# A gated linear-attention kernel with two feed-forward layers: units of one chunk of two batches, vector work moved behind the scores, fewer and larger loads, narrower second block

### What is the reference?

```python
q, k, v, alpha: (4 batches, 8 heads, 768 tokens, 48)
for t in range(S):
    state = alpha[:, :, t, :, None] * state + einsum('bhd,bhe->bhde', k[:, :, t], v[:, :, t])
    y[:, :, t] = einsum('bhd,bhde->bhe', q[:, :, t], state)
x = y as (3072 tokens, 384)
h = x @ w_in1;  x = (h * sigmoid(1.702 * h)) @ w_out1      # w_in1: 384 x 2048
h = x @ w_in2;  out = (h - tanh(h)) @ w_out2
```

### Which lines change?

- A unit is now one chunk of the eight heads of two batches instead of two chunks of one batch; the count of units and items stays. `attn_out` and `hidden` hold tokens in that order, and the last stores put each block back to its two batches. Items of the last chunk (4 of 48) make no keys and no state.
- Alpha, queries and keys are loaded with two DMAs each (before, the queries took eight). The loads write the rows between the heads too, so five memsets go and the first loads wait for nothing; the first queries and keys are issued by ScalarE. Alpha has a load of its own, issued for two units ahead. The weights of layer one come in four pieces a side, not eight.
- VectorE does the scores first, then the states, then steps for the units ahead (`ahead`), in two parts. The products of unit 1 come before the first scores.
- In the outputs TensorE takes the state's part first and the values' part last. K4 is first in GpSimd's chain. GpSimd makes the low parts of 24 weight slices, VectorE of the other eight.
- The blocks are 256, 256, 512 ... tokens, and the first 13 of the 43 items come every five half steps (an `up` or a `down`), the others every four.

```diff
-CP = SEQ // (2 * C)
-UNITS = BATCH * CP
+CHUNKS = SEQ // C
+UNITS = BATCH // 2 * CHUNKS
 ITEMS = 2 * UNITS
 
 P = 128
 KC = DM // P
 NF = FF // P
 TB = 512
-WIDTHS = [256, 384, 384, 512, 512, 512, 512]
+WIDTHS = [256, 256, 512, 512, 512, 512, 512]
 L1B = len(WIDTHS)
 L2B = TOK // TB
 FIRST = [sum(WIDTHS[:t]) for t in range(L1B)]
 LEAD = 5
-SHARE = [6, 8, 8, 8, 8, 5, 0]
...
-def gaps():
-
-    scores_at, outputs_at, j = {}, {}, LEAD
-    for T in range(L1B):
-        for n in range(SHARE[T]):
-            scores_at[T * NF + 2 * n] = j
-            outputs_at[T * NF + 2 * n + 1] = j
-            j += 1
-    assert j == ITEMS
+def visits():
+
+    scores_at, outputs_at = {}, {}
+    for j in range(LEAD, ITEMS):
+        i = j - LEAD
+        at, later = (5 * i, 4) if i < 13 else (66 + 4 * (i - 13), 3)
+        scores_at[at] = outputs_at[at + later] = j
...
+        def load_rows(eng, dst, src, U, done):
+
+            bb, ch = divmod(U, CHUNKS)
+            rows = src[bb * SL * PD:(bb + 1) * SL * PD, ch * C:(ch + 1) * C].rearrange("(s r) t -> r s t", s=SL)
+            eng.dma_start(dst[0:HS], rows[0:HS]).then_inc(done, 16)
+            eng.dma_start(dst[HS:PX], rows[D:PD]).then_inc(done, 16)
+
+        def load_q(eng, U):
+            load_rows(eng, R1[U % 2][:, :, R1W - C:R1W], qT, U, q_loaded[U % 2])
+
+        def load_k(eng, U):
+            load_rows(eng, K1[U % 2][:].rearrange("p (s t) -> p s t", s=SL), kT, U, k_loaded[U % 2])
+
         def last_unit(T):
-            return -(-(FIRST[T] + WIDTHS[T]) // (2 * C)) - 1
+            return (FIRST[T] + WIDTHS[T]) // (2 * C) - 1
...
+            def load_alpha(U):
+                if U:
                     sp.wait_ge(t_step, (U - 1) * T_STEPS + T_AL)
                     sp.wait_ge(q_step, (U - 1) * Q_STEPS + Q_AL)
+                load_rows(sp, AL[:].rearrange("p (s t) -> p s t", s=SL), aT, U, al_loaded)
+
+            def load_qk(U):
                 if U >= 2:
                     sp.wait_ge(z_done, 2 * U - 2)
-                for hd in range(2):
-                    sp.dma_start(AL[head_rows(hd), :].rearrange("d (p t) -> d p t", p=QP), of(aT, hd)
-                                 ).then_inc(qa_loaded[u], 16)
-                for hd in range(2):
-                    for p in range(QP):
-                        sp.dma_start(R1[u][head_rows(hd), 2 * p:2 * p + 2, R1W - C:R1W],
-                                     of(qT, hd)[:, p, :].rearrange("d (c t) -> d c t", c=2)).then_inc(qa_loaded[u], 16)
-                for hd in range(2):
-                    sp.dma_start(K1[u][head_rows(hd), :].rearrange("d (p t) -> d p t", p=QP), of(kT, hd)
...
-            load_qka(0)
+            load_alpha(0)
             load_v(0)
             for hd in range(2):
                 sp.dma_start(IDN[head_rows(hd), :], ident[hd * D:(hd + 1) * D, hd * D:(hd + 1) * D]
                              ).then_inc(consts_loaded, 16)
             sp.dma_start(MASK[:], masks).then_inc(mask_loaded, 16)
             load_w(0)
-            load_qka(1)
+            load_alpha(1)
+            load_qk(1)
             load_v(1)
-            for g in (1, 2, 3):
-                load_w(g)
+            load_w(1)
+            load_alpha(2)
             stored = 0
             for U in range(1, UNITS + 1):
                 if U + 1 < UNITS:
-                    load_qka(U + 1)
+                    load_qk(U + 1)
                     load_v(U + 1)
-                if U == 1:
-                    for g in range(4, NF // 2):
-                        load_w(g)
                 store_y(U - 1)
                 for T in range(L1B):
                     if last_unit(T) == U - 1:
                         load_x(T)
-                if stored < L1B - 2 and 2 * U - 1 >= LEAD + sum(SHARE[:stored + 1]):
+                if U == 1:
+                    for g in range(2, NF // 4):
+                        load_w(g)
+                if U + 2 < UNITS:
+                    load_alpha(U + 2)
+                while stored < L1B - 2 and min(h for h, j in OUTPUTS_AT.items() if j == max(2 * U - 1, LEAD)) >= 2 * NF * (stored + 1) + 3:
...
+                def keys4():
+                    pool.wait_ge(k_loaded[u], (U // 2 + 1) * 32)
+                    pool.wait_ge(t_step, tbase + T_SF1)
+                    nc.gpsimd.tensor_tensor(K4[u][:], K1[u][:], SF1[:], ALU.mult).then_inc(k4_ready, 1)
+
+                pool.wait_ge(al_loaded, (U + 1) * 32)
+                pool.wait_ge(q_loaded[u], (U // 2 + 1) * 32)
+                if U:
+                    keys4()
...
-            rest = {1: range(4, 8), 3: range(8, 12), 4: range(12, NF)}
+            rest = {1: [(side, F) for F in range(5) for side in range(2)],
+                    2: [(side, F) for F in range(5, WLO1_POOL) for side in range(2)],
+                    3: [(0, F) for F in range(WLO1_POOL, 12)], 4: [(0, F) for F in range(12, NF)]}
             for U in range(UNITS):
                 chain(U)
-                for F in rest.get(U, ()):
-                    w_low(F)
+                for side, F in rest.get(U, ()):
+                    w_low(side, F)
...
             def item_outputs(j):
-                U, pp, b, cp = item_of(j)
+
+                U, pp, bb, ch = item_of(j)
                 u = U % 2
                 pe.wait_ge(scores_ready, j + 1)
-                if j + 1 < ITEMS:
-                    keys_t(j + 1)
-                for q in range(2):
-                    for c, h in TILES:
-                        last = nc.tensor.matmul(pY[head_rows(h), 2 * c + q, :], V[u][c * C:(c + 1) * C, 2 * pp + q, h, :],
-                                                AT[c * C:(c + 1) * C, 2 * h + q, :], start=(q == 0),
-                                                stop=(cp == 0 and c == 0), skip_group_check=True)
-                last.then_inc(vat_done, 1)
-                pe.wait_ge(state_step, states_before(j + 1))
-                if pp == 0:
-                    pe.wait_ge(q64_ready, U + 1)
-
-                def from_state(h, c):
+                if j + 1 < ITEMS and made(j + 1):
+                    last = keys_t(j + 1)
+                if ch:
+                    if pp == 0:
+                        pe.wait_ge(q64_ready, U + 1)
                     for q in range(2):
-                        p = 2 * pp + q
-                        s = 2 * p + c
-                        done = nc.tensor.matmul(pY[head_rows(h), 2 * c + q, :], S[head_rows(h), p, (2 * cp + c) % 4, :],
-                                                Q64[u][head_rows(h), s * C:(s + 1) * C], start=False, stop=True,
-                                                skip_group_check=True)
+                        for h, x in TILES:
+                            z = h ^ x
+                            s = z * QP + 2 * pp + q
+                            last = nc.tensor.matmul(pY[head_rows(x), 2 * z + q, :], S[head_rows(h), ch % 2, s, :],
+                                                    Q64[u][head_rows(h), s * C:(s + 1) * C], start=(q == 0), stop=False,
+                                                    skip_group_check=True)
+                last.then_inc(sq_done, 1)
+
+                def from_values(z, x):
+                    for q in range(2):
+                        h = z ^ x
+                        done = nc.tensor.matmul(pY[head_rows(x), 2 * z + q, :], V[u][z * C:(z + 1) * C, h, 2 * pp + q, :],
+                                                AT[z * C:(z + 1) * C, 2 * h + q, :], start=(ch == 0 and q == 0),
+                                                stop=True, skip_group_check=True)
                     return done
 
-                if cp:
-                    last = from_state(0, 0)
-                last = from_state(1, 1)
-                pe.wait_ge(vat_done, j + 1)
-                if cp:
-                    last = from_state(1, 0)
-                last = from_state(0, 1)
-                last.then_inc(y_done, 1)
+                from_values(0, 0)
+                from_values(1, 0)
+                pe.wait_ge(sq_done, j + 1)
+                from_values(0, 1)
+                from_values(1, 1).then_inc(y_done, 1)
...
+            load_q(act, 0)
+            load_k(act, 0)
             plain_queries(0)
-            two_slices(0)
-            two_slices(1)
             act.wait_ge(kt0_done, 1)
             copy_keys()
-            early = ((2, 3, 4), (5, 6, 7), (8, 9, 10), (11, 12, 13), (14, 15))
+            for F in range(4):
+                two_slices(F)
+            early = ((4, 5), (6, 7), (8, 9, 10, 11), (12, 13), (14, 15))
...
             def states(j):
-                U, pp, b, cp = item_of(j)
-                dve.wait_ge(x_done, j + 1)
+                U, pp, bb, ch = item_of(j)
+                if not made(j):
+                    return
+                if ch == 0:
+                    nc.vector.tensor_copy(S[:, 1, :, :].rearrange("p (z s) e -> p z s e", z=2)[:, :, 2 * pp:2 * pp + 2, :],
```

(127 more changed lines are left out.)

171 lines of the change are left out of this document (87 added, 84 removed).

### What did one profiled run look like?

The page is one execution under the profiler, slowest core; times in us unless marked ns, Lnnn a source line. Parts: engine busy times, 40 slices in busy tenths (PEclk is TensorE's granted clock), DMA queues, the critical chain, the costliest instruction groups (busy, mean ns, idle before and its releaser), DMA issues.

```text
span 1099.8 us, 21617 instructions
## 1 busy us (share of the span) xinstructions
PE 979.2 (89%) x9056; PEld 820.1 (75%) x9056; DVE 560.8 (51%) x1342; ACT 339.8 (31%) x648; POOL 283.3 (26%) x338
## 2 busy tenths in 40 slices
PE   1346778999898999999999979999999999999997
PEld 1336777878787777777778868888888888888886
DVE  5987666666756656665764212243433333333332
ACT  1231223222222323322232335533333333333332
POOL 5654333334534344443330035300000000000000
PEclk9976889999989999999999999999999999999999
DMA  4521122222221223212120043300101010010000
GB/s 118 185 80 37 38 59 52 49 69 52 59 66 43 66 48 78 68 37 66 41 63 15 30 129 99 117 1 1 58 1 58 1 58 1 1 58 1 29 1 29
DMA packets 97296, 56.67 MB, mean 52 GB/s; under 512 B 51248, under 2 KB 89520, under 8 KB 97200
## 3 DMA queue, kind: packets, MB, share of 16 engines
q1 hardware_dynamic: 97200, 55.30, 18.4%
HBM read 41.11 MB, written 14.16 MB: 50 GB/s over the span
## 4 chain that ended last, share of the span: by engine, by line
PE 71%; DVE 22%; issue 4%; DMA 1%; SPq 1%; ACT 1%; ACTq 0%; DVEq 0%
PE pO L609 27%; PE pH L592 24%; PE pX L592 9%; DVE scores L838 8%; DVE f L732 4%; PE pX L504 3%; PE pZ L557 2%; DVE state L808 2%; PE pZ L487 2%; DVE sf L732 1%; PE pZ L545 1%; DVE scores L815 1%; PE pX L512 1%; DVE t L732 1%; DVE g_lo L854 1%
## 5 line engine op out<-in xcount | busy, mean ns | idle before, releaser
L609 PE MATMUL pO<-g_hi,w_hi 128*128 128x512 f32 (+2 forms) x624 | 240.4, 385 | 12.3 <-DVE g_lo L854 11.9
L609 PE MATMUL pO<-g_hi,w_lo 128*128 128x512 f32 (+2 forms) x624 | 233.3, 374 | 0.0
L609 PE MATMUL pO<-g_lo,w_hi 128*128 128x512 f32 (+2 forms) x624 | 233.2, 374 | 0.0
L854 DVE TENSOR_TENSOR g_lo<-g,g_hi 128x512 fp32r<-128x512 f32 (+2 forms) x208 | 142.3, 684 | 159.1 <-ACT g_hi L697 159.1
L592 PE MATMUL pH<-x_hi,w_hi 128*128 128x512 f32 (+2 forms) x480 | 187.5, 391 | 10.5 <-ACT g L693 5.6
L592 PE MATMUL pH<-x_lo,w_hi 128*128 128x512 f32 (+2 forms) x480 | 182.2, 380 | 0.0
L592 PE MATMUL pH<-x_hi,w_lo 128*128 128x512 f32 (+2 forms) x480 | 181.7, 378 | 0.0
L396 POOL TENSOR_TENSOR r<-r,alpha 112x128 f32<-112x128 f32 (+2 forms) x120 | 90.2, 768 | 254.8 <-DMA r<-q_t 251.0
L609 PEld LDWEIGHTS pO<-g_hi,w_hi 128*128 128x128 f32 x624 | 117.7, 189 | 42.8 <-DVE g_lo L854 18.1
L697 ACT ACTIVATE g_hi<-g 128x512 fp32r<-128x512 f32 (+2 forms) x208 | 124.7, 599 | 78.0 <-DVE g L913 74.5
L693 ACT ACTIVATE g<-pH 128x512 f32<-128x512 f32 (+2 forms) x112 | 59.8, 534 | 254.0 <-PE pH L592 254.0
(11 more groups left out here) (62 smaller groups left out, 1218.8 us busy)
## 6 DMA issues: line engine op xcount, KB each, us to landing
alpha<-a_t SPq DMA_DIRECT2D x48, 96.0 KB, 2.3
r<-q_t SPq DMA_DIRECT2D x192, 24.0 KB, 1.8
k<-k_t SPq DMA_DIRECT2D x48, 96.0 KB, 2.3
v<-v_l SPq DMA_DIRECT2D x96, 48.0 KB, 2.4
attn_out<-y SPq DMA_DIRECT2D x48, 96.0 KB, 2.3
x_raw<-hidden SPq DMA_DIRECT2D x6, 768.0 KB, 5.8
out_t<-o SPq DMA_DIRECT2D x6, 768.0 KB, 4.3
w_raw<-w_in SPq DMA_DIRECT2D x8, 384.0 KB, 5.3
```

Of the source, the lines that this page charges most:

```text
L609: last = nc.tensor.matmul(pO[m][:, 0:w], wout(wp, f, m), gp[N % 2][:, 0:w], start=(f == 0 and n == 0), stop=(f == NF - 1 and n == 2))
L854: nc.vector.tensor_tensor(GL[N % 2][:, 0:w], g_raw(N), GH[N % 2][:, 0:w].bitcast(F32), ALU.subtract).then_inc(gl_done, 1)
```

### What were the times without the change?

| | before |
|---|---|
| time, median of 3 | 1094.33 us (1093.78 to 1101.58) |
| profiled execution: time, span | 1101.56 us, 1099.8 us |
| TensorE matmuls (PE) busy | 979.2 us, 89% |
| VectorE (DVE) busy | 560.8 us, 51% |
| ScalarE (ACT) busy | 339.8 us, 31% |
| GpSimd (POOL) busy | 283.3 us, 26% |
| chain that ended last, by engine | PE 71%, DVE 22%, issue 4%, DMA 1% |
| predicated copies into the scores (L838), the largest group | 288, 366 ns mean |
| decayed-query products on GpSimd (L396), the largest group | 120, 768 ns mean |

### What happened to the run time?

The kernel now needs 3.6% less time.

| kernel | median | ratio to before |
|---|---|---|
| before | 1096.56 us (1093.78 to 1101.58, 4 runs) | |
| after | 1058.59 us (1049.89 to 1062.83, 4 runs) | 0.9639 [0.9565, 0.9712] |

What follows compares the result with a forecast made beforehand. The prediction took TensorE to set the end once layer one runs, VectorE before that. Minus 17, minus 22, minus 10 and plus 8 gave minus 41 of 1094: 1054 us, 8 times in 10 between 1036 and 1080.

Steps and rivals of the forecast that it cites:

- The score waits go: TensorE's 32.3 us of waits for last score copies in layer one mostly go, 10 left for narrow blocks: minus 22 us.
- The start: Five leading items take 8.5 to 9 us each, not 12, so layer one starts near 65 us: minus 17 us.
- Idle time and slow clock from 80 to 140 us: TensorE's 17 us idle and 0.76 clock shrink, as 13 items not 14 share the first 32 steps: minus 10 us.
- Block edges: Block six's outputs come about two steps later, its x load may stall TensorE; with 256-byte load rows, plus 8 us.
- The case against: GpSimd's sixteen weight slices between chains of units 1 to 3 delay its chain, VectorE waits, TensorE stalls: 1108 us; slower 0.07.

### Why was the prediction right, and where only its sum was?

The forecast was 1054 us; the kernel took 1058.59 us, against 1096.56 us before. The main cause of the gain: once layer one runs, TensorE no longer waits for VectorE's masking of the scores. Before, it waited 72.3 us in all for the last score copy, 32.3 us of that behind 130 us; in the kernel after it waits 31.8 us in all, every one of them before layer one starts, and the second number is zero. That masking was slow because of the steps that VectorE did between the copies for the next unit (products of alpha, decayed keys), and these steps were slow because two engines met. They ran while GpSimd worked on the same unit; two of them, worth 0.2 us each, were held for 1.25 and 0.96 us in the mean. A single number shows it: with GpSimd's key product delayed until all twelve product steps were done, and nothing else touched, the old kernel fell from 1098.8 to 1047.4 us.

Point by point:

- **The score waits go, minus 22 us net.** The forecast named the right wait: 32.3 us are gone. It left 10 us for later low parts of the activations in the narrow blocks, and from 60 to 250 us those waits did grow by 10.1 us, from 8.2 to 18.3. But it had half the reason. It said that the steps stand between the copies. In the kernel after, putting them back changed nothing that could be measured (1056.7 us); in the old kernel, moving them behind the copies gave 44 us, and leaving them there but undisturbed gave 51 us. Either remedy takes most of this wait away, and so two remedies of one wait don't add in full. The change as it stands uses the first: its steps are still held, only behind the copies (the step on 32 elements takes 1.00 us in the mean). With the old order, places and widths put back in it, the steps between the copies fall where GpSimd stands still (0.17 us for the same step), and that kernel took 1055.9 us.
- **The start, minus 17 us.** This term was mis-sized: layer one's first matmul came at 74.94 us, 7.3 us earlier and not 17. The forecast counted the weight slices taken off VectorE as gain and missed what they do on GpSimd: runs of ten and six slices held a product step for 5.64 us and a key step for 6.62 us. The old kernel had such a hold as well, 6.16 us for two of VectorE's weight slices beside four of GpSimd's, just before its layer one. With each slice waiting for the one before, the low part of the first block's x started at 68.3 us instead of 73.9 and the kernel took 1045.4 us. The old kernel with only its steps moved behind the copies reached that point at 72.5 us, so the slices taken off VectorE can't be shown to have brought anything at the start.
- **Idle time and slow clock from 80 to 140 us, minus 10 us.** Idle time fell by 6.8 us (17.3 to 10.5) and the granted clock rose from 0.76 to 0.94; what the clock was worth no run tells. The reason given, wider spacing of the items, is not borne out: with the old, closer places alone TensorE's idle time in this stretch is 9.5 us, and with the old places and widths the kernel was 20 us faster, 1039.0 us. The new schedule costs time.
- **Block edges, plus 8 us.** Behind 130 us TensorE waits 3.6 us for one block's x, where it waited for none before. The edges were feared more than they cost.
- **The case against** was GpSimd's slices between its chains, 1108 us, a figure with no working behind it. It had VectorE wait for GpSimd's late results. The slices did cost time, 13 us by the kernel in which they were kept apart, but by holding VectorE's operations; that is too little to turn the sign.

So the sum came out within 5 us of the median partly by luck: the start gave 10 us less than forecast, and the rest, 31 us of the 38, some 7 us more than the 24 us that the other terms add up to. TensorE's idle time behind 240 us, 23.3 to 5.9 us of 360, is where the removed wait shows most; how the rest of the difference splits among the terms no run tells.

### What carries over to other kernels?

When a small VectorE operation has a mean several times that of its larger neighbours, lay GpSimd's timeline beside it before moving anything: here one semaphore value gave 51 us of 1098, where the whole change gave 38. Give GpSimd's long side work gaps, and place both engines' SBUF work at different times; VectorE's predicated copies from PSUM could stand beside GpSimd here (0.37 us in the mean in either kernel). After a change with several parts, undo each in the finished kernel too: two of the parts here cost 20 us together and were hidden by the rest, and the kernel without them and with the engines kept apart takes 1019 us.

### What did the runs show of the hardware?

- A VectorE operation with two SBUF inputs beside back-to-back GpSimd operations of 1 us each was held for 5.64 and 6.62 us, the length of five or six of them. When each GpSimd operation waited for the one before, that was gap enough: the first of the two then took 0.49 us, no product step beside the slices took over 1.3 us, and no key step over 2.2 us.
- Some copies from SBUF to SBUF were held as well: a copy of 16 elements took 1.25 us beside a GpSimd product in the old kernel with the steps moved behind, and 0.17 us alone.
- Recorded busy time of VectorE contains such holds. In the kernel after, VectorE was busy 588.4 us for 560.8 before, and the kernel was faster; 588 us is not its work.
